# Attention and two MLPs on one core: all 16 pairs ahead of the MLPs, two in flight, and MLP tiles of 512 tokens

## What was changed

All 16 pairs run first. A round `a` has six steps; in each, TensorE does a score of pair `a` (pieces 0 to 5) and later pieces of pair `a - 1`, so two pairs are in flight, on two sets of buffers and of score banks. The 64 matmuls of `w3 @ w_out2` are spread over rounds 1 to 15 (`fold_slots`). The last round has only pair 15, with the first two blocks of the first MLP between its pieces. Then both MLPs run as one sequence of steps in tiles of 512 tokens (6 tiles each), with weights brought in as slices of 128 columns of the hidden layer during the first and the last tile of the first MLP. There is one program block in place of three. In the second MLP the low part of `a * b` is computed by GpSimd, which before was done by VectorE. The parts of the diff that carry this:

```diff
-TOK = SEQ // 2
+TOK = 512
...
+def fold_slots():
+    at = {}
+    for r in range(1, ROUNDS - 1):
+        for j, n in ((2, 1), (3, 2), (5, 1)):
+            at[r, j] = n
+        if r <= 4:
+            at[r, 4] = 1
     return at
...
+EARLY_AT = {8: ("x", 0), 9: ("x", 1), 10: ("x", 2), 11: ("w", 0), 12: ("w", 1), 13: ("w", 2), 14: ("w", 3)}
+SLICE_LOAD_AT = {7: 0, 8: 1, 9: 2, 12: 3}
...
+        SET = [W_HI + 4 * 3 * KB, W_LO + 4 * 3 * KB]
+        MASKED_COLS = 2 * (2 + MASKED - 1) * SLOT
+        kw = [[at(f"k{n}_set{r}", SET[r] + 3 * KB * n, [P, SEQ]) for n in range(2)] for r in range(2)]
+        qw = [at(f"q_set{r}", SET[r] + 6 * KB, [P, SEQ]) for r in range(2)]
+        prod = [at(f"products_set{r}", SET[r] + 9 * KB, [P, SEQ]) for r in range(2)]
+        vsets = [at(f"v_sets{r}", SET[r] + 12 * KB, [P, 2, SETS, NC2, HD]) for r in range(2)]
+        scores_sb = [at(f"scores_set{r}", SET[r] + 21 * KB, [P, MASKED_COLS + 2 * SLOT]) for r in range(2)]
...
         y_bank = bank[0:2]
+        wp_bank = bank[2:4]
+        h_bank = bank[2:4]
+        acc_bank = [sc[0][:, 0, :], sc[0][:, 1, :], sc[1][:, 0, :]]
+        a_bank = [sc[1][:, 1, :], bank[1]]
+        b_bank = [bank[0], bank[2]]
+        out_bank = acc_bank + [bank[3]]
...
+        def of_round(a):
+            return a if a < PAIRS else None, a - 1 if a >= 1 else None
...
+        def three_passes(pe, o, w, x, first, last):
+            pe.matmul(o, w[0], x[0], start=first, stop=False)
+            pe.matmul(o, w[0], x[1], start=False, stop=False)
+            return pe.matmul(o, w[1], x[0], start=False, stop=last)
...
+                def x_load(u):
+                    if due(DK * (u - 1)):
+                        sp.wait_ge(s_xlo, DK * (u - 1))
+                    if u < TILES:
+                        sp.dma_start(x_raw[u % 2][:, :, :], xs_columns(u)).then_inc(s_x[u % 2], 16)
+                    else:
+                        sp.wait_ge(s_x2o, 16 * (u - TILES + 1))
+                        sp.dma_start(x_raw[u % 2][:, :, :], x2s[u - TILES].rearrange("p (k t) -> p k t", k=DK))\
+                          .then_inc(s_x[u % 2], 16)
...
+                def h_block(n):
+                    i, f = divmod(n, F1)
+                    if n < 2:
+                        pe.wait_ge(s_wplo, F2 - 1 + n)
                     else:
                         pe.wait_ge(s_g, n - 1)
+                    if i == 0:
+                        pe.wait_ge(s_wlo, f + 1)
                     for k in range(DK):
                         if f == 0:
                             pe.wait_ge(s_xlo, DK * i + k + 1)
+                        mm = three_passes(pe, h_bank[n % 2][:, :], [w[:, f, P * k:P * (k + 1)] for w in (wb_hi, wb_lo)],
+                                          [x[i % 2][:, k, :] for x in (x_hi, x_lo)], k == 0, k == DK - 1)
                     mm.then_inc(s_h, 1)
+                def acc_block(n):
+                    i, f = divmod(n, F1)
+                    pe.wait_ge(s_ghi, n + 1)
+                    pe.wait_ge(s_glo, n + 1)
                     for m in range(DK):
+                        if f == 0 and due(i):
+                            pe.wait_ge(s_x2, DK * (i - 1) + m + 1)
+                        mm = three_passes(pe, acc_bank[m],
+                                          [w[:, f, DM + P * m:DM + P * (m + 1)] for w in (wb_hi, wb_lo)],
+                                          [g_hi[n % RING][:, :], g_lo[n % RING][:, :]], f == 0, f == F1 - 1)
                     mm.then_inc(s_acc, 1)
...
+                def out_block(n):
+                    j, f = divmod(n - N1, F2)
+                    pe.wait_ge(s_ghi, n + 1)
+                    pe.wait_ge(s_glo, n + 1)
+                    if n == N1:
+                        pe.wait_ge(s_x2, DK * TILES)
+                        pe.wait_ge(s_g, N1)
+                    for s in range(SUB):
+                        if f == 0 and due(j):
+                            pe.wait_ge(s_oc, SUB * (j - 1) + s + 1)
+                        mm = three_passes(pe, out_bank[s][:, 0:DM],
+                                          [x[n % RING][:, P * s:P * (s + 1)] for x in (g_hi, g_lo)],
+                                          [x[:, f, :] for x in (wp_hi, wp_lo)], f == 0, f == F2 - 1)
+                        mm.then_inc(s_fin, 1)
+                pe.wait_ge(s_pool_zero, 1)
+                for a in range(ROUNDS):
+                    p, q = of_round(a)
+                    for j in range(SKEW):
+                        if p is not None:
+                            score(p, j)
+                        if q is not None:
+                            if j == 0:
+                                score(q, 6)
+                                score_v(q, 0)
+                            elif j == 1:
+                                score(q, 7)
+                                for k in (1, 2, 3):
+                                    score_v(q, k)
+                            elif j == 2:
+                                k_transpose(q)
+                                fold(a, j)
+                                score_v(q, 4)
+                            elif j == 3:
+                                fold(a, j)
+                                k_v(q)
+                            elif j == 4:
+                                for k in (5, 6, 7):
+                                    score_v(q, k)
+                                fold(a, j)
+                            else:
+                                q_state(q)
+                                fold(a, j)
+                        if p is None and j in (2, 4):
+                            h_block(j // 2 - 1)
+                for n in range(2, N + 2):
+                    if n < N1:
+                        h_block(n)
+                    elif n < N:
+                        ab_block(n)
+                    if n - 2 < N1:
+                        acc_block(n - 2)
+                    else:
+                        out_block(n - 2)
...
             @block.vector
...
+                for a in range(ROUNDS):
+                    p, q = of_round(a)
+                    for j in range(SKEW):
+                        if p is not None:
+                            if j >= 1:
+                                q_update(p, j - 1)
+                            if p == 1 and j == 0:
+                                dve.wait_ge(s_pool_zero, 2)
+                            mask(p, j)
+                        if q is not None:
+                            if j == 0:
+                                q_update(q, 5)
+                                mask(q, 6)
+                            elif j == 1:
+                                q_update(q, 6)
+                            elif j == 3:
+                                states(q)
+                        for m in folded_in(a, j):
+                            wp_low(m)
+                        if j == 4 and a in EARLY_AT:
+                            kind, n = EARLY_AT[a]
+                            if kind == "x":
+                                x_low(0, n)
+                            else:
+                                slice_low(n)
+                        if j == 5 and a + 1 < PAIRS:
+                            q_first(a + 1)
...
+                for n in range(N):
+                    if n < N1:
+                        i, f = divmod(n, F1)
+                        leaky(n)
+                        if i == 0 and f + EARLY < F1:
+                            slice_low(f + EARLY)
+                        if i == TILES - 1 and 4 <= f < 4 + F2:
+                            slice_low(F1 + f - 4)
+                        if 6 <= f < 6 + DK:
+                            x_low(i + 1, f - 6)
+                    else:
+                        i, f = divmod(n - N1, F2)
+                        a_times_b(n)
+                        if i + 1 < TILES and 3 <= f < 3 + DK:
+                            x_low(TILES + i + 1, f - 3)
```

More of the change, by code:

```diff
@@ L47, with fold_begin, folded_in, build @@
 F1, F2 = FF1 // P, FF2 // P
-TOK = SEQ // 2
+TOK = 512
+SUB = TOK // P
 TILES = NB * SEQ // TOK
[L50 to L68, removed]
-    return at
[L74 to L79, removed]
+N1 = TILES * F1
+N2 = TILES * F2
+N = N1 + N2
+SLICE = 2 * DM
+RING = 4
+STAGES = 3
+EARLY = 4
+SKEW = 6
+ROUNDS = PAIRS + 1
+SBUF_BASE = 16512
+def fold_slots():
[5 more added lines that the diff above has]
+            at[r, 4] = 1
+    return at
+FOLD = fold_slots()
+assert sum(FOLD.values()) == F2 * F2
+def fold_begin(r, j):
+    return sum(n for at, n in FOLD.items() if at < (r, j))
+def folded_in(r, j):
+    before = (r, j - 1) if j else (r - 1, SKEW - 1)
+    first = fold_begin(*before)
+    return [m for m in range(F2) if first < F2 * (m + 1) <= first + FOLD.get(before, 0)]
+EARLY_AT = {8: ("x", 0), 9: ("x", 1), 10: ("x", 2), 11: ("w", 0), 12: ("w", 1), 13: ("w", 2), 14: ("w", 3)}
+SLICE_LOAD_AT = {7: 0, 8: 1, 9: 2, 12: 3}
+def build(nc, qka, vset, vnat, masks, identity, alpha, wbc, w3t, w_out2, out):
```

(207 more changed lines are left out.)

1067 lines of the change are left out of this document (352 added, 715 removed).

## The program it belongs to

```python
# q, k, v, alpha: (4, 8, 768, 48) fp32
for t in range(768):                      # linear attention with a decay
    state = alpha[:, :, t, :, None] * state + einsum('bhd,bhe->bhde', k[:, :, t], v[:, :, t])
    y[:, :, t] = einsum('bhd,bhde->bhe', q[:, :, t], state)
x = y.transpose(0, 2, 1, 3).reshape(3072, 384)
h = x @ w_in                              # 384 x 2048
x = (maximum(h, 0) + alpha1 * minimum(h, 0)) @ w_out      # 2048 x 384
h = ((x @ w1) * (x @ w2)) @ w3            # 384 x 1024, 384 x 1024, 1024 x 1024
out = h @ w_out2                          # 1024 x 384
```

## Baseline

| | us |
|---|---|
| median of 3 runs (1026.8 to 1029.23) | 1028.03 |
| profiled execution | 1030.08 |
| its span | 1028.2 |
| PE (TensorE matmul) busy | 967.2 (94%) |
| DVE (VectorE) busy | 456.0 (44%) |
| POOL (GpSimd) busy | 319.1 (31%) |
| ACT (ScalarE) busy | 281.4 (27%) |
| mean granted TensorE clock | 0.983 |

### Its profile

One profiled execution on the slowest core, in us unless ns is written; L12 is line 12 of the kernel. 1 busy time (PEld: TensorE's weight loads), 2 busy tenths in 40 slices (PEclk: granted clock), 3 DMA queues, 4 the chain that ended last, 5 costly groups with the idle time before them and its releaser, 6 DMA issues. The chain is left out here.

```text
span 1028.2 us, 27479 instructions
## 1 busy us (share of the span) xinstructions
PE 967.2 (94%) x11792; PEld 874.3 (85%) x11792; DVE 456.0 (44%) x796; ACT 281.4 (27%) x585; POOL 319.1 (31%) x363
## 2 busy tenths in 40 slices
PE   3887969999999999999999999998999999999998
PEld 2544558888888888898898899998999999999997
DVE  2555545555546546546546544442432222222221
ACT  1333322232222222222222221212332222322322
POOL 4324415545545545545545523232000000000000
PEclk9899979999999999999999999999999999999999
DMA  7656532422422422422422232010110110110000
GB/s 255 181 161 161 166 115 55 111 93 42 118 86 50 130 79 51 123 79 57 129 70 60 89 98 91 2 45 15 56 47 1 47 47 1 47 47 1 24 24 24
DMA packets 25816, 79.08 MB, mean 77 GB/s; under 512 B 3296, under 2 KB 12640, under 8 KB 21984
## 3 DMA queue, kind: packets, MB, share of 16 engines
q1 hardware_dynamic: 25696, 77.32, 25.8%
HBM read 62.56 MB, written 14.16 MB: 75 GB/s over the span
## 5 line engine op out<-in xcount | busy, mean ns | idle before, releaser
L831 POOL TENSOR_TENSOR g_lo<-g,g_hi 128x384 fp32r<-128x384 f32 x128 | 142.7, 1119 | 176.8 <-ACT g_hi L859 176.8
L811 DVE TENSOR_SCALAR g<-bank,alpha_sb 128x384 f32<-128x384 f32 x128 | 79.1, 618 | 197.2 <-PE bank L684 194.5
L859 ACT CAST g_hi<-g 128x384 fp32r<-128x384 f32 x128 | 65.8, 514 | 349.3 <-DVE g L813 349.3
L461 POOL TENSOR_TENSOR wc_raw<-wc_raw,even_x_raw 128x384 f32<-128x384 f32 x96 | 102.7, 1069 | 141.9 <-PE score_banks L322 115.5
L682 PE MATMUL bank<-x_hi,wb_hi 128*128 128x384 f32 x384 | 137.6, 358 | 7.4 <-DVE x_lo L801 4.6
L684 PE MATMUL bank<-x_hi,wb_lo 128*128 128x384 f32 x384 | 129.9, 338 | 0.0
L683 PE MATMUL bank<-x_lo,wb_hi 128*128 128x384 f32 x384 | 129.6, 338 | 0.0
L996 DVE TENSOR_TENSOR ab<-a_sb,bank 128x384 f32<-128x384 f32 x64 | 35.6, 556 | 174.7 <-ACT a_sb L1041 174.7
L682 PE MATMUL more_score_banks<-g_hi,wb_hi 128*128 128x384 f32 x256 | 94.0, 367 | 1.0
L469 ACT COPY wc_raw<-wc_raw 128x384 f32<-128x384 f32 x112 | 64.6, 576 | 80.0 <-PE score_banks L322 47.5
L683 PE MATMUL more_score_banks<-g_lo,wb_hi 128*128 128x384 f32 x256 | 86.0, 336 | 0.0
(11 more groups left out here) (93 smaller groups left out, 1914.8 us busy)
## 6 DMA issues: line engine op xcount, KB each, us to landing
wc_raw<-v_sets SPq DMA_DIRECT2D x16, 1152.0 KB, 5.4
wc_raw<-qka SPq DMA_DIRECT2D x32, 432.0 KB, 6.2
wb_stage<-wb SPq DMA_DIRECT2D x24, 256.0 KB, 4.5
v_rows_sb<-v_rows SPq DMA_DIRECT2D x16, 288.0 KB, 3.4
attention_out<-y_sb SPq DMA_DIRECT2D x32, 144.0 KB, 2.3
first_mlp_out<-x_out SPq DMA_DIRECT2D x8, 576.0 KB, 4.7
w_sb<-w3t SPq DMA_DIRECT2D x8, 512.0 KB, 8.2
out<-out_sb SPq DMA_DIRECT2D x7, 576.0 KB, 3.4
```

What stands on the lines that cost most here:

```text
L461: pool.tensor_tensor(dst, src, f.unsqueeze(3).to_broadcast(list(src.shape)), ALU.mult)\
L811: dve.tensor_scalar(t, h, 0.0, alpha_sb[:, f:f + 1], ALU.min, ALU.mult).then_inc(s_neg, 1)
L831: pool.tensor_tensor(g_lo[f % G_RING][:, :], g[f % 2][:, :], g_hi[f % G_RING][:, :].bitcast(F32), ALU.subtract).then_inc(s_glo, 1)
L859: act.copy(g_hi[f % G_RING][:, :], g[f % 2][:, :]).then_inc(s_ghi, 1)
```

## Expected

PE was taken to bound the kernel throughout: 278 us for 15 rounds, 36 for start, first and last round, 687 for MLPs and 5 for turns and end gave 1006, less hidden splits 1004 us, range 980 to 1030.

## Measured

Change in run time: +2.8%.

| | before | after |
|---|---|---|
| median, us | 1027.76 | 1056.68 (1051.54 to 1062.77, 4 runs) |
| ratio | | 1.0282, interval 1.0225 to 1.034 |
| profiled execution, its span | 1030.08, 1028.2 | 1055.28, 1053.2 |
| PE busy | 967.2 (94%) | 945.7 (90%) |
| mean granted clock | 0.983 | 0.969 |

A forecast was written before the change was run, and what follows sets the result against it.

The forecast's parts named there:

- a round of 18.5 us: Attention, two pairs in flight: 13.8 + 59.0 / 16 + 1 = 18.5 us a round, 278 us for 15 rounds.
- 13.8 us of a well filled pair: Attention before, between stores at 142.26 and 607.61 us: 12 pairs, less six first-MLP tiles, give 13.8 us a pair.
- 1 us of waits: Attention rounds: 1 us added to each round's 13.8 us pair and 59.0 / 16 us share of w3 * w_out2.
- The wait for the mask: Attention rounds: each of six steps waits for a mask and a q update behind its score.
- The start with the first two rounds: Beginning of attention: start 10 us, first round 14 us, then a round at 18.5 us.
- the last round: End of attention, the round after the 15 at 18.5 us: taken as 12 us.
- the sum of 1006: Whole kernel: 278 + 36 + 687 + 5 = 1006 us, before a little taken off for hidden splits.
- The MLPs 11.5 us cheaper: Both MLPs, with 2592 matmuls of 512 columns and 576 of 384: 687 us against 699, about 11.5 us less.
- a fixed 13.3 ns: MLP matmuls: of 173.3 ns for 384 columns, 160 are columns at 2.4 GHz and 13.3 are paid per matmul.
- The single pair at 16.4 us: First batch before: a lone pair's 31.2 us, less 14.8 us of w3 * w_out2, leaves 16.4 us.
- The fear of 0.92: Attention rounds: without the MLP's long matmuls the granted clock may stay near 0.92.
- The way to slower: Attention: two pairs don't fill each other's waits, lower-clock rounds take 21 us, total 1043 us; chance of slower 0.13.

The follow-up runs named there:

- run 12: Not a label of a run: the words are part of "didn't run 12 of its 16 pairs alone", said of the kernel before; no follow-up has this name.

## Looking back

### Why the prediction was wrong

**The main cause.** The change moves all 16 pairs of attention ahead of the MLPs. Attention then runs on PE without the MLP's long matmuls between, and PE uses up its code faster than it comes. Code comes in blocks of 256 instructions. A block lasted 7.7 us where pairs were set among MLP matmuls, and 5.2 us, stops included, in the rounds of two pairs in flight. The stops for code were 9.7 us in 465 us of the kernel before and 59.1 us in 263 us of the kernel after; over the whole kernels 29.1 and 80.2 us, so they grew by 51 us, more than the 29 us that the kernel lost. With the scores and their products with V in a third of the instructions the kernel takes 982.1 us; with all attention loads done once, 1015.0 us; as it is, 1056.7 to 1060.4 us.

**The failed step: a round of 18.5 us.** The prediction put a round together from 13.8 us of a well filled pair, 3.7 us of w3 * w_out2 and 1 us of waits. It took 20.3 us. PE's busy time of 194.57 us in 263 us is 15.0 us a round, less than the 17.5 us allowed; the idle rest is 5.3 us, not 1. So the term that failed is the waits. The wait for the mask, which was foreseen, is only 1.3 us of the 5.3; with VectorE's work cut short it fell from 16.8 to 4.9 us in the window and the kernel still took 1055.9 us. The other 4.0 us is the wait for code, which the prediction left out. Fourteen rounds of 20.3 us instead of 18.5 are 25 us. The start with the first two rounds took 50.0 us to the first store instead of 42.5, and the last round some 6 us more than assumed, beside the MLP matmuls in it. With the 12 us of the MLPs below, this is the whole miss of 50 us against the sum of 1006.

The kernel before had shown the sign. PE's waits in its first block, 20 to 125 us, where pairs run without MLP matmuls, held

```profile
PE bank L344 <- issue: 9.0, 3, 4.8
```

in the middle of groups of 24 matmul records. The first block ends at about 141 us on PE, not at 125.

**The MLPs 11.5 us cheaper.** The prediction read a fixed 13.3 ns into each matmul, from a column at 2.4 GHz that no row had shown, and so had tiles of 512 tokens cheaper than tiles of 384. The time went by columns: 173.3 ns for 384 and 231.1 ns for 512. The MLPs stayed at 699 us. Tiles of 512 are still worth having in this kernel: with 384 it took 18 to 21 us more. Of that 3.4 us is in the steady tiles of the first MLP, and 10 us in the two tiles in which weights are split beside each step; that the longer step hides this splitting was not tested by itself.

**The single pair at 16.4 us.** The prediction took the matmuls of w3 * w_out2 out of a lone pair's 31.2 us as if they stood in PE's way. With an eighth of them the kernel before got 13 us faster, not 52: the rest had gone into PE's waits, or was taken back by the granted clock, which fell from 0.91 to 0.53. With the kernel after changed to one pair in flight, a pair takes 27.3 us with them and the kernel 1166.4 us. This made two in flight look worth little over one and the filled 13.8 us look near. Two in flight does save 7 us a pair (27.3 against 20.3 us); but the kernel before didn't run 12 of its 16 pairs alone. It had them among the MLP's matmuls, where PE was busy 450.3 of 465 us and code came in time.

**The clock.** The fear of 0.92 was right: 0.90 was granted in the rounds. It goes with the stops: with the scores and products in a third of the instructions it was 0.97. PE was busy 74% of the window in the first and 84% in the second. The Trainium skill, page "TensorE: Matmul & The Clock Gate", part 1, says that the gate follows how busy PE was, and these two runs agree. How much of the loss is the stop itself and how much the slower clock behind it was not taken apart.

**The way to slower** that was named, two pairs that don't fill each other's waits and rounds of 21 us at the lower clock, had the clock and about the round right, and the mechanism wrong: the two pairs do fill each other's waits, all but the 1.3 us a round for the mask. That its 1043 us came nearer to the measured time than the forecast is in part luck.

### What to carry to other kernels

Before moving small matmuls away from large ones, count PE's instructions against time: here 256 of them (matmuls and weight loads) took 4 to 5 us to come, and "issue" waits in the middle of a group without waits show a stretch that needs them faster. Long rows in the loads beside it can make it worse: cutting those of Q, K and alpha from 9216 to 3072 bytes, in six loads in place of two, made the kernel before 2.3% faster (1004.5 us), with no other change.

### What the runs showed of the hardware that was not expected

- Other loads hold code fetches up, and not by their bytes alone. Without the 864 KB a round of Q, K and alpha the kernel after took 1032.1 us, without the 1152 KB of V 1052.1 us. Both come in rows of 9216 bytes, but a packet of Q, K and alpha took 0.84 us and one of V 0.35 us (medians). Cutting the first to rows of 3072 bytes, 0.13 us each, brought 17 to 21 us in the kernel after; cutting V's to 2304 bytes brought nothing clear. So the long packets are the likely cause; what makes them long stays open.
- That smaller rows help by the fetch alone, and not also by landing sooner, was not shown: between 20 and 607 us stops for code fell by 12.0 + 6.9 us in the kernel before, and its time by 24.6.
- With all attention loads left out but the first, 37.8 us of stops in 263 us remained.
- A matmul of split operands took 0.451 ns a column at both sizes, at a granted clock of 1.00 (231.1 / 512 and 173.3 / 384).
